# A fourth of six key tiles split in every pair, the softmax denominators on GpSimd, and a bias in place of an extra column

**Trace summary.** One profiled execution on the slowest core, in us unless ns is written; L12 is line 12 of the kernel. 1 busy time (PEld: TensorE's weight loads), 2 busy tenths in 40 slices (PEclk: granted clock), 3 DMA queues, 4 the chain that ended last, 5 costly groups with the idle time before them and its releaser, 6 DMA issues.

```text
span 685.2 us, 10351 instructions
## 1 busy us (share of the span) xinstructions
PE 643.5 (94%) x3684; PEld 589.7 (86%) x3684; DVE 392.9 (57%) x642; ACT 308.4 (45%) x611; POOL 225.4 (33%) x238
## 2 busy tenths in 40 slices
PE   3599999999999998989999789999999999999998
PEld 2499988989989988978988779998999999999996
DVE  3378899999999989259955777522222222221112
ACT  2478777777868787344543444331112011201110
POOL 0615364638374534168714347321000000000000
PEclk9999999999999999989999989999999999999999
DMA  6846455555656421111014223000000000000001
GB/s 174 232 104 167 124 147 123 148 128 142 152 139 158 112 71 32 25 30 47 13 26 159 77 109 122 1 1 15 31 0 1 21 25 0 0 29 18 1 1 46
DMA packets 38729, 50.56 MB, mean 74 GB/s; under 512 B 18528, under 2 KB 22880, under 8 KB 38688
## 3 DMA queue, kind: packets, MB, share of 16 engines
q1 hardware_dynamic: 38688, 50.03, 26.8%
HBM read 25.00 MB, written 3.19 MB: 41 GB/s over the span
## 4 chain that ended last, share of the span: by engine, by line
PE 77%; DVE 16%; issue 3%; ACT 3%; DMA 1%; SPq 0%; POOL 0%; DVEq 0%; POOLq 0%
PE psum L1273 58%; PE psum L1360 7%; PE psum L1335 7%; DVE gate L1024 3%; DVE neg_max L973 3%; PE psum L1353 2%; PE psum L1354 2%; DVE x_lo L1030 1%; DVE sums L994 1%; DVE den_floor L1002 1%; DVE den_e L1004 1%; PE psum L1481 1%; DVE g_lo L1060 1%; DVE hash_bits L962 1%; DMA pencol<-in_pen_in 1%
## 5 line engine op out<-in xcount | busy, mean ns | idle before, releaser
L1242 DVE SCALAR_TENSOR_TENSOR h_lo<-psum,h_hi 128x384 fp32r<-128x384 f32 x64 | 35.7, 558 | 171.1 <-ACT h_hi L915 171.1
L915 ACT ACTIVATE h_hi<-psum 128x384 fp32r<-128x384 f32 x64 | 31.5, 492 | 177.2 <-PE psum L1273 177.2
L718 ACT ACTIVATE probs<-psum,neg_max 128x768 f32<-128x768 f32 x96 | 86.9, 905 | 27.3 <-DVE neg_max L973 26.2
L973 DVE TENSOR_REDUCE neg_max<-psum 128x1 f32<-128x770 f32 x96 | 91.0, 948 | 14.1 <-PE psum L1273 11.9
L1273 PE MATMUL psum<-a1k,a1q 128*128 128x384 f32 x192 | 79.4, 414 | 9.8 <-ACT probs L718 7.7
L1273 PE MATMUL psum<-unt_hi,w_hi 128*128 (+1 forms) x256 | 87.0, 340 | 0.0
L1273 PE MATMUL psum<-unt_lo,w_hi 128*128 (+1 forms) x256 | 86.2, 337 | 0.0
L1273 PE MATMUL psum<-unt_hi,w_lo 128*128 (+1 forms) x256 | 85.9, 336 | 0.0
L1273 PE MATMUL psum<-w_lo,h_hi 128*128 128x512 f32 x192 | 75.9, 395 | 0.0
L1273 PE MATMUL psum<-w_hi,h_lo 128*128 128x512 f32 x192 | 75.8, 395 | 0.0
L1273 PE MATMUL psum<-w_hi,h_hi 128*128 128x512 f32 x192 | 74.6, 389 | 0.0
(11 more groups left out here) (154 smaller groups left out, 1411.8 us busy)
## 6 DMA issues: line engine op xcount, KB each, us to landing
w_raw<-in_w SPq DMA_DIRECT2D x8, 1024.0 KB, 7.7
qk_raw<-in_qk SPq DMA_DIRECT2D x16, 384.0 KB, 4.9
a1k<-qk_hi SPq DMA_DIRECT2D x32, 192.0 KB, 3.3
a1q<-qk_hi SPq DMA_DIRECT2D x16, 192.0 KB, 2.8
a2q<-qk_hi SPq DMA_DIRECT2D x16, 192.0 KB, 3.5
a1q<-qk_lo SPq DMA_DIRECT2D x16, 192.0 KB, 3.8
a2k<-qk_lo SPq DMA_DIRECT2D x16, 192.0 KB, 3.8
v<-in_v SPq DMA_DIRECT2D x16, 192.0 KB, 3.1
```

Of the source, the lines that this page charges most:

```text
L718: act.activation(halves(probs[u % PBUF][:, :]), ring("s", u), ACT.Exp, bias=neg_max[:, col:col + 1], accum_out=den[:, col:col + 1]).then_i ...
L915: act.activation(h_hi[:, (j % 2) * HALF:(j % 2 + 1) * HALF], psum[:, j % 2, 0:HALF], ACT.Relu).then_inc(h_hi_ready, 1)
L973: dve.tensor_reduce(neg_max[:, col:col + 1], psum[:, bank:bank + 2, 0:HALF + 1], AX.XY, ALU.max, negate=True).then_inc(max_done, 1)
L1242: dve.scalar_tensor_tensor(h_lo[:, half], psum[:, j % 2, 0:HALF], 0.0, bits(h_hi[:, half]), ALU.max, ALU.subtract).then_inc(h_lo_ready, 1)
```

**Old kernel.**

| | value |
|---|---|
| time, median of 3 runs | 686.54 us |
| the profiled execution: its time, its span | 687.0 us, 685.2 us |
| busy share of the span: TensorE (PE) / VectorE (DVE) / ScalarE (ACT) / GpSimd (POOL) | 94% / 57% / 45% / 33% |

**Task.**

```python
def _attn_ref(q, k, v, proj):            # q, k, v: (2, 8, 768, 64), proj: (64, 6)
    q_bits = (np.einsum('bhsd,dk->bhsk', q, proj) > 0)
    k_bits = (np.einsum('bhsd,dk->bhsk', k, proj) > 0)
    ...                                   # six bits make a bucket number
    mask = q_bucket[:, :, :, None] == k_bucket[:, :, None, :]
    scores = scale * np.matmul(q, k.transpose(0, 1, 3, 2))
    scores = np.where(mask, scores, -1000000000.0)
    scores = scores - np.max(scores, axis=-1, keepdims=True)
    attn = np.exp(scores)
    attn = attn / (np.sum(attn, axis=-1, keepdims=True) + 1e-09)
    return np.matmul(attn, v)
# then, for x of shape (2, 768, 512):
#   x = sigmoid(causal_conv5(x)) * (x @ w_val) @ w_out
#   u = x + real(fft(fft(x, axis=1), axis=2))
#   out = u + relu(layernorm(u) @ w_ch1) @ w_ch2
```

**Patch.**

- The constant column goes. Buffers are 256 wide per key tile, and TINY is added as a bias while ScalarE evicts the turned weights; VectorE adds the same in the subtraction. The extra `even_v` addition, its semaphore and the memsets of the column are gone.
- Bank 1 is split in every pair, so four of six key tiles are split always. `pb_hi` and `pb_lo` are double-buffered.
- The denominators' floor and sum move from VectorE to GpSimd. The test on the maximum becomes `min(den, 1e-9)`. The reciprocal stays on VectorE, two steps later, and the store of the reciprocals and its broadcast come one step later.

```diff
-def b_split(g):
-    return g % 2 == 0
 def lows_until(g):
-    return g + (g + 1) // 2
+    return 2 * g
...
         @block.gpsimd
+            def add_floors(n):
+                cols = slice(n % 2 * T, (n % 2 + 1) * T)
+                pool.wait_ge(probs_ready, T * (n + 1))
+                if n >= 1:
+                    pool.wait_ge(rec_ready, n)
+                pool.tensor_scalar(den_floor[:, :], den[:, cols], 1e-9, S * TINY, ALU.min, ALU.max).then_inc(den_step, 1)
+                pool.wait_ge(den_step, 2 * n + 1)
+                pool.tensor_tensor(den_e[:, :], den_floor[:, :], den[:, cols], ALU.add).then_inc(den_step, 1)
...
                     scale_x(n - 1)
                     pool.wait_ge(x_ready, n)
+                if i % T == 4 and 0 <= n < NH:
+                    add_floors(n)
...
         @block.scalar    # turned_hi
-                dst = (pa_hi[g % 2], pb_hi if b_split(g) else pb, pc[g % 2])[b]
-                act.copy(kt_pairs(dst[:, :])[:, :, 0:QW], kt_pairs(psum[:, T_BANK + b, :])).then_inc(pt_ready, 1)
+                dst = (pa_hi[g % 2], pb_hi[g % 2], pc[g % 2])[b]
+                act.activation(dst[:, :], psum[:, T_BANK + b, :], ACT.Copy, bias=TINY).then_inc(pt_ready, 1)
...
         @block.vector    # turned_lo, take_sums, reciprocals
-                dve.tensor_tensor(kt_pairs(lo[:, :])[:, :, 0:QW], kt_pairs(psum[:, T_BANK + b, :]), bits(kt_pairs(hi[:, :])[:, :, 0:QW]),
-                                  ALU.subtract).then_inc(pt_lo_ready, 1)
+                dve.scalar_tensor_tensor(lo[:, :], psum[:, T_BANK + b, :], TINY, bits(hi[:, :]),
+                                         ALU.add, ALU.subtract).then_inc(pt_lo_ready, 1)
...
-                    dve.tensor_tensor(even_v[rows, :], half_x[p % 2][rows, QW:QW + 1], psum[rows, PV_BANK, QW:QW + 1], ALU.add).then_inc(even_ready, 1)
-                    dve.wait_ge(even_ready, n + 1)
...
-                dve.scalar_tensor_tensor(dst, pair_of(psum[rows, PV_BANK, 0:QW]), even_v[rows, :],
-                                         pair_of(half_x[p % 2][rows, 0:QW]), ALU.add, ALU.add).then_inc(sums_ready, 1)
+                dve.tensor_tensor(dst, pair_of(psum[rows, PV_BANK, 0:QW]), pair_of(half_x[p % 2][rows, :]), ALU.add).then_inc(sums_ready, 1)
...
-                dve.wait_ge(probs_ready, T * (n + 1))
-                dve.tensor_scalar(den_floor[:, :], neg_max[:, cols], BIG / 8, S * TINY, ALU.is_lt, ALU.max).then_inc(den_step, 1)
-                dve.wait_ge(den_step, 2 * n + 1)
-                dve.scalar_tensor_tensor(den_e[:, :], den_floor[:, :], 1e-9, den[:, cols], ALU.min, ALU.add).then_inc(den_step, 1)
...
-                if i % 2 == 1 and 0 <= i < UNITS and b_split(i // 2):
+                if i % 2 == 1 and 0 <= i < UNITS:
                     turned_lo(i // 2, 1)
-                if i % T == 3 and 0 <= n < NH:
+                if i % T == 5 and 0 <= n < NH:
                     reciprocals(n)
...
         @block.tensor    # weigh_v
                 split_bank(0, pa_hi[p % 2], pa_lo[p % 2], lows_until(p) + 1)
-                if b_split(p):
-                    split_bank(1, pb_hi, pb_lo, lows_until(p) + 2)
-                else:
-                    whole_bank(1, pb)
+                split_bank(1, pb_hi[p % 2], pb_lo[p % 2], lows_until(p) + 2)
                 whole_bank(2, pc[p % 2])
```

More of the change, by code:

```diff
@@ L42 @@
 QW = 2 * P
-PW = QW + 2
 T_BANK, PV_BANK = 4, 7
 VK = 4
-def b_split(g):
-    return g % 2 == 0
 def lows_until(g):
-    return g + (g + 1) // 2
+    return 2 * g
 def hash_at(i):
@@ L118 @@
 Y_AT = 35072
-CONSTS = 1 + 2 * 6 + 2
+CONSTS = 1 + 2
 X_SLOTS = (80, 82, 84, 86)
@@ L190, in build @@
         a2k = [after(f"a2k{s}", S, F32R) for s in range(SETS)]
[L191 to L197, removed]
+        pa_hi = [after(f"pa_hi{i}", 2 * QW, F32R) for i in range(2)]
+        pa_lo = [after(f"pa_lo{i}", 2 * QW, F32R) for i in range(2)]
+        pb_hi = [after(f"pb_hi{i}", 2 * QW, F32R) for i in range(2)]
+        pb_lo = [after(f"pb_lo{i}", 2 * QW, F32R) for i in range(2)]
+        pc = [after(f"pc{i}", 2 * QW) for i in range(2)]
         neg_max = after("neg_max", 2 * T)
@@ L202, in build @@
         rec_c = after("rec_c", 2 * T)
-        even_v = after("even_v", 1)
         wa_sum = after("wa_sum", P)
@@ L223, in build @@
         probs = [after(f"probs{i}", S) for i in range(PBUF)]
+        half_x = [after(f"half_x{i}", QW) for i in range(2)]
         assert top[0] <= gv_at
@@ L268, in build @@
         tiles = lambda ap: ap.rearrange("p (t d) -> p t d", t=T)
-        def kt_pairs(ap):
-            return ap.rearrange("p (k w) -> p k w", k=2)
         psum = ctx.enter_context(nc.psum_tensor("psum", [P, 8, BANK], F32))
@@ L316, in build @@
         half_ready = sem("half_ready")
-        even_ready = sem("even_ready")
         sums_ready = sem("sums_ready")
@@ L476, in _ @@
                 pair, n = i // (2 * T), i // T
-                if i % T == 4 and 0 <= n < NH:
+                if i % T == 5 and 0 <= n < NH:
                     store_rec(n)
-                if i % T == 0 and 1 <= n <= NH:
+                if i % T == 1 and 1 <= n <= NH:
                     spread_rec(n - 1)
@@ L544, in _ @@
             pool.memset(ones[:, :], 1.0).then_inc(consts_ready, 1)
-            for buf in (*(bits(x[:, :]) for x in (*pa_hi, pb_hi)), pb[:, :], *(x[:, :] for x in pc)):
-                pool.memset(kt_pairs(buf)[:, :, QW:QW + 1], TINY).then_inc(consts_ready, 1)
-                pool.memset(kt_pairs(buf)[:, :, QW + 1:PW], 0.0).then_inc(consts_ready, 1)
             for par in range(2):
@@ L735, in other_half @@
                     act.wait_ge(sums_ready, p - 1)
-                act.copy(half_x[p % 2][own, :], psum[other, PV_BANK, 0:PW]).then_inc(half_ready, 1)
+                act.copy(half_x[p % 2][own, :], psum[other, PV_BANK, 0:QW]).then_inc(half_ready, 1)
             def hi_x(b, c):
@@ L975, in turned_lo @@
             def turned_lo(g, b):
-                hi, lo = ((pa_hi[g % 2], pa_lo[g % 2]), (pb_hi, pb_lo))[b]
+                hi, lo = ((pa_hi[g % 2], pa_lo[g % 2]), (pb_hi[g % 2], pb_lo[g % 2]))[b]
                 dve.wait_ge(pt_ready, 3 * g + b + 1)
-                dve.tensor_tensor(kt_pairs(lo[:, :])[:, :, 0:QW], kt_pairs(psum[:, T_BANK + b, :]), bits(kt_pairs(hi[:, :])[:, :, 0:QW]),
-                                  ALU.subtract).then_inc(pt_lo_ready, 1)
+                dve.scalar_tensor_tensor(lo[:, :], psum[:, T_BANK + b, :], TINY, bits(hi[:, :]),
+                                         ALU.add, ALU.subtract).then_inc(pt_lo_ready, 1)
             def take_sums(p):
@@ L986, in take_sums @@
                 dve.wait_ge(half_ready, p + 1)
-                if c == 0:
-                    if n >= 2:
-                        dve.wait_ge(x_ready, n - 1)
-                    dve.tensor_tensor(even_v[rows, :], half_x[p % 2][rows, QW:QW + 1], psum[rows, PV_BANK, QW:QW + 1], ALU.add).then_inc(even_ready, 1)
-                    dve.wait_ge(even_ready, n + 1)
+                if c == 0 and n >= 2:
+                    dve.wait_ge(x_ready, n - 1)
                 pair_of = lambda ap: ap.rearrange("r (t p) -> r t p", t=2)
                 dst = sums[rows, :].rearrange("r (p t) -> r t p", t=T)[:, 2 * c:2 * c + 2, :]
-                dve.scalar_tensor_tensor(dst, pair_of(psum[rows, PV_BANK, 0:QW]), even_v[rows, :],
-                                         pair_of(half_x[p % 2][rows, 0:QW]), ALU.add, ALU.add).then_inc(sums_ready, 1)
+                dve.tensor_tensor(dst, pair_of(psum[rows, PV_BANK, 0:QW]), pair_of(half_x[p % 2][rows, :]), ALU.add).then_inc(sums_ready, 1)
             def reciprocals(n):
@@ L1326, in turn_probs @@
                     if g > 0 and b == 1:
-                        if b_split(g - 1):
-                            pe.wait_ge(pt_lo_ready, lows_until(g))
-                        else:
-                            pe.wait_ge(pt_ready, 3 * g - 1)
+                        pe.wait_ge(pt_lo_ready, lows_until(g))
                     if g > 0 and b == 2:
@@ L1340, in weigh_v @@
                 n, par = p // HT, p // HT % 2
-                dst, both = psum[:, PV_BANK, 0:PW], psum[:, PV_BANK, 0:QW]
+                dst = psum[:, PV_BANK, 0:QW]
                 if p % HT == 0:
@@ L1352, in split_bank @@
                         w = slice((2 * b + m) * P, (2 * b + m + 1) * P)
-                        pe.matmul(dst, vs[par][:, w], hi[:, m * PW:(m + 1) * PW], start=b == 0 and m == 0, stop=False)
-                        pe.matmul(both, vs[par][:, w], lo[:, m * PW:m * PW + QW], start=False, stop=False, skip_group_check=True)
+                        pe.matmul(dst, vs[par][:, w], hi[:, m * QW:(m + 1) * QW], start=b == 0 and m == 0, stop=False)
+                        pe.matmul(dst, vs[par][:, w], lo[:, m * QW:(m + 1) * QW], start=False, stop=False)
                 def whole_bank(b, buf):
@@ L1359, in whole_bank @@
                         w = slice((2 * b + m) * P, (2 * b + m + 1) * P)
```

(2 more changed lines are left out.)

**Forecast.** TensorE and VectorE were taken to share the limit in the attention; with VectorE's load level (15 us added, 15 gone) and TensorE's down 9.6 us, about 6 us should show: 680.5 us, between 674 and 686.5 us.

**Outcome.** Change in run time: -0.46%.

| | before | after |
|---|---|---|
| time, median (6 runs each) | 686.43 us | 683.34 us (682.01 to 684.85) |
| ratio, after to before | | 0.9954, 95% interval 0.9936 to 0.9972 |
| the profiled execution: time, span | 687.0, 685.2 us | 682.01, 680.2 us |
| DVE busy / POOL busy, whole span | 392.9 / 225.4 us | 389.5 / 235.3 us |

The kernel is 0.46% faster, about 3.1 us. The two profiled executions lie 5 us apart, since the one of before was slower than its median and the one of after faster; the medians are what counts.

A forecast was written before the change was run, and what follows sets the result against it.

The forecast's parts named there:

- the 6 us: Whole kernel: a little over half of TensorE's 9.6 us saving should show, as TensorE and VectorE alternate on the chain.
- share the limit: In the attention, TensorE and VectorE are both busy over 37 of most 40 us, and the chain passes between them.
- its 9.6 us: On TensorE: splitting bank 1 in the 24 odd pairs saves up to 0.40 us each, 9.6 us.
- held VectorE for 25 us: On VectorE: floor and sum take 1.57 us a head, 25 us for 16 heads, mostly waiting for GpSimd.
- half of these waits: On VectorE: the following tap can meet the same GpSimd operation, so half of 25 us counts as gained, near 12 us.
- 2 to 3 us on VectorE: On VectorE: gain from dropping the addition of the constant column, 2 to 3 us.
- a balance that came out level: VectorE's load: about 15 us added by 24 more subtractions against 15 us gone, so about level.
- have room for a bias and two small operations: ScalarE, 31 of 40 us busy, and GpSimd, 20 of 40, were said to have room for the added work.
- The rival for a slower kernel: On VectorE: GpSimd waits move whole to the taps, some 8 us gained against 15 added, 690.5 us; slower: chance 0.11.

The follow-up runs named there:

- the version with the floors first: The whole change, but GpSimd makes floor and sum before it scales the last head's result: 672.76 us, ratio 0.9809 to the kernel before.
- the version with the floors between: The whole change, but GpSimd makes floor and sum between scaling a head's result and the keys' low part: 673.35 us, ratio 0.9814 to the kernel before.

**Why the prediction was right, and where it was off.**

The forecast was 680.5 us, between 674 and 686.5 us, and faster by over 0.3%. The kernel took 683.34 us, 3.1 us or 0.46% faster (interval 0.28% to 0.64%). The direction and the range held; the forecast gain was 6 us, twice the measured one, and its make-up was wrong. That the time fell in the range was in part luck: the 6 us were to come from the split and did not come, and 3 us came from a part that the forecast had counted in only to keep VectorE's load level.

The main cause of the outcome: the net gain of about 3 us is that of the bias in place of the extra column, which alone took the kernel to 682.76 us, 2.9 us below the kernel before on the same chip (685.69 us). The whole change without the bias was not run, so this rests on the two times being alike. The split and the move of floor and sum together added nothing that shows, because GpSimd made the sum too late in every second head. Its list put a 1.83 us operation, the low part of queries and keys, ahead of it, VectorE waited for the sum (4.8 us in five places), and its next tap then ran into GpSimd's next operation (2.46 us instead of 1.10). With floor and sum ahead of that one operation and nothing else changed, the kernel took 673.35 us, 10 us less; with them ahead of the scaling as well, 672.76 us.

- That TensorE and VectorE share the limit, and that odd pairs lasted 4.96 and split ones 4.56 us: right; in the kernel after, every pair lasts 4.58 us where TensorE sets the pace. With the split but with floor and sum left on VectorE the kernel took 684.46 us, against 682.76 without the split. VectorE, busy for over 38 of every 40 us there, had no room for it.
- That the split would show about 6 of its 9.6 us: right in size, but only where the sum was in time. Taking the split out of the version with the floors first moved it from 672.76 to 678.75 us, 6.0 us.
- That floor and sum held VectorE for 25 us, mostly waiting for GpSimd: supported. Leaving them out, with the split on, was worth 13.25 us (684.46 to 671.21 us). That operations of the two engines hold each other is seen both ways in the traces: VectorE's floor ended at 216.90 us, when GpSimd's operation did (216.87), and with the tap put ahead of the reciprocal, GpSimd's floor of 0.19 us took 0.78 us and ended with VectorE's tap (186.97 and 186.93). The Trainium skill, page "SBUF — State Buffer", section "Who interferes with whom", says that the two engines lock a shared pair of ports for a whole instruction, and that VectorE needs it in a two-port mode or, against a GpSimd operation that reads SBUF, with two inputs in SBUF. The traces agree: the tap, with two inputs in SBUF, took 2.46 us beside GpSimd's operation, and the subtraction, which has one of its two in PSUM, kept its 0.68 us beside the same kind of operation.
- That half of these waits would move on to the taps: too much. With floor and sum left out, the five taps of two heads grew by 0.48 us together, a sixth of the 2.82 us that went. In the change as made they grew by 0.77 us, a quarter of the 3.15 us of floor and sum in two heads before.
- That replacing the column would give 2 to 3 us on VectorE: right for the addition alone (16 times 0.15 us); that the 48 sums would be shorter too, by 0.06 us each or 3.0 us together, it left out. And the forecast counted it as part of a balance that came out level, when replacing the column was the whole of what showed.
- **The step that failed:** "ScalarE (31 of 40 us busy) and GpSimd (20 of 40) have room for a bias and two small operations." GpSimd had room as a share, and not at the step in question. The two operations took 0.4 us, and VectorE lost 1.6 to 2.1 us for every two heads, in front of the reciprocal and in the tap behind it, as against the version with the sum in time. The forecast also took no account of the later reciprocal: its broadcast reached GpSimd later, so that GpSimd's scaling, which stands ahead of the sum, waited for it 74.1 us in 13 places, where it had waited 18.0 us in two. A busy share says nothing of when an in-order engine comes to an operation.
- The rival for a slower kernel, all waits moving on to the taps, did not happen. What ate the gain was a wait that the forecast didn't consider.

Two further tests came out otherwise than expected. Taking the tap ahead of the late reciprocal should have removed the stall and did not (682.81 us), since the tap met the same GpSimd operation. And a reciprocal made a step later, with the sum in time, did cost time: 679.63 us against 673.35. The time per two heads hardly changed (30.30 against 30.09 us). The largest piece was one wait near the end of the loop, for transfers issued behind the late store, which took 4.3 us instead of 1.4; some 2 us more came behind it, where TensorE's granted clock fell to 0.50 for a while. In the change as it was made that wait near the end is 1.4 us, the same as in the version with the sum in time, so a late reciprocal is not what separates those two. How much of the 10 us is the wait for the sum and how much the tap's meeting with GpSimd no run separates, as both end together when the sum comes in time; in the trace the two are about alike, 0.88 and 0.76 us for every two heads.

**What to carry to other kernels.**

When a small operation moves to an engine that is half idle, look at what stands ahead of it in that engine's own list at the step where the result is wanted, and how long that engine waits before it gets there; here the position of 0.4 us of work was worth 10 us. Measure the parts of a bundled change one by one and together: the split was worth nothing, or 6 us, depending on an order in another engine's list. And where VectorE and GpSimd both work from SBUF, a wait that releases both at once can make the next operations collide, as here.

**What the runs showed of the hardware that was not expected.**

- An operation on six numbers a partition is long only because of its neighbour: GpSimd's floor took 0.19 us, and 0.78 us beside a tap on VectorE; VectorE's took 161 ns at least and 1395 ns at most in the kernel before.
- The 64 x 256 `sums` operation from PSUM took 693 ns with a scalar operand in SBUF and three inputs, and 630 ns as a plain addition of two. Over 48 of them that is 3.0 us; whether it is what the bias gained was not tested by itself.
- ScalarE's eviction with a bias took 0.59 to 0.60 us, as against 0.58 to 0.60 us for the plain copy: the constant was nearly free.
- In the kernel before, TensorE's granted clock was 1.00 from 17 to 34 us. In nine of the twelve changed kernels it was 0.50 to 0.60 there, near its lower level of 1.2 GHz (0.52 with the floors first), with TensorE about as busy before it (5.05 and 5.01 us of the first 17). It cost little: the second `hash_bits` came at 38.38 us before, at 39.00 in the whole change, and at 38.73 in the version with the floors between, which kept its clock. What brings it on stays open.
